# Blockwise triangular substitution in a delta-rule kernel: folded couplings replaced by seven stages over all batches

### Which function is being tuned?

```python
k_n = k / (np.linalg.norm(k, axis=-1, keepdims=True) + 1e-06)
for t in range(S):
    y[:, :, t] = np.einsum('bhd,bhde->bhe', q[:, :, t], state)
    v_old = np.einsum('bhde,bhd->bhe', state, kt)
    state = state + bt[:, :, :, None] * np.einsum('bhd,bhe->bhde', kt, vt - v_old)
# then, on x = y with the heads side by side
x = elu(x @ w_in) @ w_out
x = gelu_sigmoid(x @ w_in2) @ w_out2
```

### Which lines change?

The couple is gone. For each sub-row r of a block, a sweep multiplies the Gram rows by the part of the solution that stands in `u_sb`, VectorE subtracts it from the residual, and a solve multiplies by the diagonal inverse. All four batches go at once, batch b into column quadrant b: four solves and three sweeps in all, one stage in each of the steps 21 to 27; `yT` and `state` follow in steps 28 to 30. In the first block each stage is done in two halves of two batches, with the remaining Gram products (`gramQ`) between them. The mask for keys now also clears what lies right of the sub-diagonal blocks, by two additional `affine_select` instructions on GpSimd at the start. The evacuations of sweeps and solves are four instructions of 32 partitions each, one for each batch.

```diff
-CONSTS_POOL, CONSTS_DVE = 9, 3
+CONSTS_POOL, CONSTS_DVE = 11, 3
...
+ALL = tuple(range(B))
+HALVES = (ALL[:B // 2], ALL[B // 2:])
...
-    groups = [[] for _ in range(2 * B + 2)]
-    for b in range(B):
-        groups[b].append(("couple", b))
-        groups[b + 1].append(("solve", b))
-        groups[b + 5].append(("yT", b))
-        groups[b + 6].append(("state", b))
-    for n in range(B + SUBS - 2):
-        groups[n + 2].append(("sweep", n))
...
+    groups = [[("solve", (0, ALL))]]
+    for r in range(1, SUBS):
+        groups += [[("sweep", (r, ALL))], [("solve", (r, ALL))]]
+    groups += [[("yT", 0), ("yT", 1)], [("yT", 2), ("yT", 3), ("state", 0)], [("state", 1), ("state", 2), ("state", 3)]]
+    return groups
...
-    order += [("gramQ", j) for j in range(4)] + [("couple", 0), ("solve", 0)] + [("gramQ", j) for j in range(4, 8)]
-    for b in range(1, B):
-        order += [("couple", b), ("solve", b), ("sweep", b - 1)]
...
+    order += [("solve", (0, first)), ("solve", (0, second))]
+    for r in range(1, SUBS):
+        order += [("sweep", (r, first)), ("sweep", (r, second)), ("gramQ", 2 * r - 2), ("gramQ", 2 * r - 1),
+                  ("solve", (r, first)), ("solve", (r, second))]
+    order += [("gramQ", 6), ("gramQ", 7)] + [("yT", b) for b in ALL] + [("state", b) for b in ALL]
...
+            nc.gpsimd.affine_select(out=by_block, in_=by_block, compare_op=ALU.is_gt, fill=0.0, base=SUB,
+                                    pattern=[[SUB, SUBS], [0, SUB]], channel_multiplier=-1).then_inc(consts_pool, 1)
+            pool.wait_ge(consts_pool, 7)
+            nc.gpsimd.affine_select(out=by_block, in_=by_block, compare_op=ALU.is_gt, fill=1.0, base=1,
+                                    pattern=[[-SUB, SUBS], [0, SUB]], channel_multiplier=1).then_inc(consts_pool, 1)
...
+                if stage == "solve":
+                    ps, (r, batches) = filled(act, "solve", i, it), i
+                    for b in batches:
+                        last = nc.scalar.copy(u_sb[SUB * r:SUB * r + SUB, b * H:(b + 1) * H, 0:D],
+                                              ps[SUB * b:SUB * b + SUB, 0:HD].rearrange("p (h e) -> p h e", e=D))
                     last.then_inc(slot_read_act, 1)
...
+                    for b in batches:
+                        own = slice(b * H, (b + 1) * H)
+                        before = u_sb[rows, own, 0:D] if it else v_sb[rows, own, :]
+                        last = nc.vector.tensor_tensor(
+                            u_sb[rows, own, 0:D], before,
+                            ps[SUB * b:SUB * b + SUB, 0:HD].rearrange("p (h e) -> p h e", e=D), ALU.subtract)
...
-                if (stage, i) == ("sweep", 1):
+                if (stage, i) == ("place", SUBS - 1):
                     norms("sums", 1)
...
+                    for a in range(H):
+                        for b in batches:
+                            h = b * H + a
+                            right = u_sb[:, h, 0:D] if it or r else v_sb[:, h, :]
+                            last = nc.tensor.matmul(ps[SUB * b:SUB * b + SUB, a * D:(a + 1) * D],
+                                                    tinv_t[:, h, SUB * r:SUB * r + SUB], right, start=True, stop=True)
...
+                    for a in range(H):
+                        for b in batches:
+                            h = b * H + a
+                            last = nc.tensor.matmul(ps[SUB * b:SUB * b + SUB, a * D:(a + 1) * D],
+                                                    gq[0:P - SUB, h, 0, SUB * r:SUB * r + SUB], u_sb[0:P - SUB, h, 0:D],
+                                                    start=True, stop=True)
```

More of the change, by code:

```diff
@@ L51, in column_groups @@
     return groups
-def sweeps_of(n):
-    return [(r, n + 1 - r) for r in range(1, SUBS) if 0 <= n + 1 - r < B]
+ALL = tuple(range(B))
+HALVES = (ALL[:B // 2], ALL[B // 2:])
 LATE = 21
 def make_groups():
-    groups = [[] for _ in range(2 * B + 2)]
-    for b in range(B):
-        groups[b].append(("couple", b))
-        groups[b + 1].append(("solve", b))
-        groups[b + 5].append(("yT", b))
-        groups[b + 6].append(("state", b))
-    for n in range(B + SUBS - 2):
-        groups[n + 2].append(("sweep", n))
-    order = ("state", "yT", "sweep", "solve", "couple")
-    return [sorted(group, key=lambda x: order.index(x[0])) for group in groups]
+    groups = [[("solve", (0, ALL))]]
[3 more added lines that the diff above has]
+    return groups
 GROUPS = make_groups()
@@ L114 @@
 STAGES = [x for s in range(STEPS) for x in SCHEDULE[s]]
-EMPTIED_BY = {"kT": "act", "gram": "dve", "resid": "dve", "couple": "act", "solve": "act", "yT": "dve",
+EMPTIED_BY = {"kT": "act", "gram": "dve", "resid": "dve", "solve": "act", "yT": "dve",
               "state": "dve", "sweep": "dve"}
@@ L127, in make_first_block @@
     order += [("columns", r) for r in column_groups(23)] + [("inverse", 0)] + [("place", n) for n in range(SUBS)]
-    order += [("gramQ", j) for j in range(4)] + [("couple", 0), ("solve", 0)] + [("gramQ", j) for j in range(4, 8)]
-    for b in range(1, B):
-        order += [("couple", b), ("solve", b), ("sweep", b - 1)]
-    order += [("sweep", 3), ("yT", 0), ("sweep", 4), ("yT", 1), ("state", 0), ("sweep", 5), ("yT", 2), ("state", 1),
-              ("yT", 3), ("state", 2), ("state", 3)]
+    first, second = HALVES
+    order += [("solve", (0, first)), ("solve", (0, second))]
[3 more added lines that the diff above has]
+    order += [("gramQ", 6), ("gramQ", 7)] + [("yT", b) for b in ALL] + [("state", b) for b in ALL]
     return order
@@ L167, in first_banks @@
             banks.append(i % 4)
-        elif stage in ("couple", "solve"):
+        elif stage in ("sweep", "solve"):
             banks.append((6, 5, 4, 3)[chain % 4])
@@ L212, in products_of @@
     return int(sum(products(*x) for x in stages))
-FILLERS = {("couple", 0): 20}
+FILLERS = {("solve", (0, HALVES[0])): 20}
 def halves(s):
@@ L255, in g_user_before @@
     return {0: -1, 1: 0, 2: -2}.get(s, s - G_RING + 1)
-def coupled(a):
-    other = a + H // 2
-    return [(0, a, 0, 0), (2, other, 0, 0), (1, a, 1, 0), (3, other, 1, 0), (1, other, 2, 64), (3, a, 2, 64)]
 VCHAIN = 4 + 2 + 4 * (SUB - 3) + 1
@@ L494, in _ @@
                                     pattern=[[1, P]], channel_multiplier=-1).then_inc(consts_pool, 1)
+            by_block = mask[:, 0, :].rearrange("p (i j) -> p i j", j=SUB)
+            pool.wait_ge(consts_pool, 6)
+            nc.gpsimd.affine_select(out=by_block, in_=by_block, compare_op=ALU.is_gt, fill=0.0, base=SUB,
[3 more added lines that the diff above has]
+                                    pattern=[[-SUB, SUBS], [0, SUB]], channel_multiplier=1).then_inc(consts_pool, 1)
             nc.gpsimd.memset(kq_t[:], 0.0).then_inc(consts_pool, 1)
@@ L767, in attention @@
                 if stage == "sweep":
[L769 to L773, removed]
+                    ps, (r, batches) = filled(dve, "sweep", i, it), i
+                    rows = slice(SUB * r, SUB * r + SUB)
+                    for b in batches:
[4 more added lines that the diff above has]
+                            ps[SUB * b:SUB * b + SUB, 0:HD].rearrange("p (h e) -> p h e", e=D), ALU.subtract)
                     last.then_inc(slot_read_dve, 1)
@@ L872, in _ @@
                 attention(stage, i, 0)
-                if (stage, i) == ("sweep", 1):
+                if (stage, i) == ("place", SUBS - 1):
                     norms("sums", 1)
-                if (stage, i) == ("sweep", 5):
+                if (stage, i) == ("sweep", (SUBS - 1, HALVES[0])):
                     norms("reciprocals", 1)
@@ L934, in attention, with of @@
                     return
-                source = {"resid": [], "couple": [], "kT": [], "gram": [("kT", i // 4)], "solve": [("resid", i)] * (it > 0),
-                          "sweep": [("solve", i), ("couple", i)] * (i < B) + [("sweep", i - 1)] * (i > 0),
-                          "yT": [("sweep", i + SUBS - 2)], "state": []}[stage]
+                def of(own):
+                    return next(x for x in table(it).slots if x[0] == "solve" and x[1][0] == SUBS - 1 and own in x[1][1])
+                if stage == "solve":
+                    r, batches = i
+                    source = [("sweep", i)] if r else [("resid", b) for b in batches] * (it > 0)
+                elif stage == "sweep":
+                    source = [("solve", (i[0] - 1, i[1]))]
+                elif stage == "yT":
+                    source = [of(i)]
+                else:
+                    source = [("kT", i // 4)] if stage == "gram" else []
                 if stage == "gram":
@@ L962, in attention @@
                         yield
-                if stage == "couple":
-                    pe.wait_ge(diag_cleared, (it + 1) * SUBS)
+                if stage == "solve":
+                    r, batches = i
                     pe.wait_ge(tinv_ready, (it + 1) * SUBS)
[L967 to L975, removed]
                     if it == 0:
```

(8 more changed lines are left out.)

### What does the profiler show before the change?

The page is one execution under the profiler, slowest core; times in us unless marked ns, Lnnn a source line. Parts: engine busy times, 40 slices in busy tenths (PEclk is TensorE's granted clock), DMA queues, the critical chain, the costliest instruction groups (busy, mean ns, idle before and its releaser), DMA issues.

```text
span 1068.3 us, 24265 instructions
## 1 busy us (share of the span) xinstructions
PE 1018.1 (95%) x10074; PEld 821.8 (77%) x10074; DVE 670.2 (63%) x1584; ACT 481.3 (45%) x774; POOL 74.4 (7%) x38
## 2 busy tenths in 40 slices
PE   5478899899999999999999999999999999999998
PEld 4366677688688888778888778888868888888887
DVE  7966699454778645678745569845559754444433
ACT  5154664753364552354562355373345364333422
POOL 4022101341000020000020000020000000000000
PEclk9699999999999999999999999999999999999999
DMA  7008586667665744957554857554756564477673
GB/s 237 0 5 237 182 267 228 212 198 195 232 182 145 209 133 120 247 166 194 165 138 122 233 163 193 166 161 122 176 170 193 161 181 130 133 223 192 193 192 103
DMA packets 79563, 184.21 MB, mean 172 GB/s; under 512 B 9056, under 2 KB 26464, under 8 KB 79456
## 3 DMA queue, kind: packets, MB, share of 16 engines
q1 hardware_dynamic: 79456, 182.68, 59.1%
HBM read 152.76 MB, written 29.88 MB: 171 GB/s over the span
## 4 chain that ended last, share of the span: by engine, by line
PE 86%; DVE 9%; ACT 2%; issue 2%; DMA 0%; POOL 0%; ACTq 0%; SPq 0%; DVEq 0%
PE y_ps L1068 35%; PE h_ps L1052 34%; PE slot L905 3%; PE slot L1012 3%; PE slot L992 2%; PE slot L958 2%; PE slot L984 1%; PE slot L971 1%; DVE lanes L739 1%; DVE inv_lane L745 1%; PE slot L1022 1%; PE slot L949 1%; DVE g_sb L812 1%; DVE gq L696 1%; DVE g_lo L826 1%
## 5 line engine op out<-in xcount | busy, mean ns | idle before, releaser
L1052 PE MATMUL h_ps<-x_hi,w_hl 128*128 128x512 f32 x1152 | 361.6, 397 | 9.3 <-DVE w_hl L799 5.0
L1068 PE MATMUL y_ps<-g_hi,w_hl 128*128 128x512 f32 x1152 | 366.0, 399 | 0.0
L1052 PEld LDWEIGHTS h_ps<-x_hi,w_hl 128*128 128x128 f32 x1152 | 211.7, 188 | 64.4 <-issue 8.3
L610 ACT CAST g_hi<-g_sb 128x512 fp32r<-128x512 f32 x192 | 119.2, 621 | 289.0 <-DVE g_sb L812 150.3
L1068 PEld LDWEIGHTS y_ps<-g_hi,w_hl 128*128 128x128 f32 x1152 | 210.5, 188 | 49.7 <-issue 6.0
L1068 PE MATMUL y_ps<-g_lo,w_hl 128*128 128x512 f32 x576 | 225.7, 392 | 0.0
L1052 PE MATMUL h_ps<-x_lo,w_hl 128*128 128x512 f32 x576 | 222.2, 393 | 0.0
L826 DVE TENSOR_TENSOR g_lo<-g_sb,g_hi 128x512 fp32r<-128x512 f32 x192 | 132.7, 691 | 85.6 <-ACT g_hi L610 85.1
L817 DVE TENSOR_TENSOR g_sb<-h_ps,e_sb 128x512 f32<-128x512 f32 x96 | 66.3, 690 | 111.9 <-ACT e_sb L605 110.5
L1068 PEld LDWEIGHTS y_ps<-g_lo,w_hl 128*128 128x128 f32 x576 | 108.2, 188 | 24.1
L1052 PEld LDWEIGHTS h_ps<-x_lo,w_hl 128*128 128x128 f32 x576 | 108.2, 188 | 23.3
(11 more groups left out here) (102 smaller groups left out, 858.5 us busy)
## 6 DMA issues: line engine op xcount, KB each, us to landing
w_hl<-w_parts SPq DMA_DIRECT2D x320, 384.0 KB, 3.2
w_parts<-w_hl SPq DMA_DIRECT2D x32, 768.0 KB, 4.5
w_raw<-w_in SPq DMA_DIRECT2D x32, 192.0 KB, 4.4
w_raw<-w_out SPq DMA_DIRECT2D x32, 192.0 KB, 4.4
k_sb<-k_tok SPq DMA_DIRECT2D x6, 768.0 KB, 6.6
kq_t<-q_t SPq DMA_DIRECT2D x12, 384.0 KB, 6.6
v_sb<-v_tok SPq DMA_DIRECT2D x6, 768.0 KB, 7.6
y_out<-out_sb SPq DMA_DIRECT2D x18, 256.0 KB, 3.9
```

What stands on the lines that cost most here:

```text
L610: nc.scalar.copy(g_hi[:, g_buffer(s), :], g_sb[:]).then_inc(g_hi_ready, 1)
L1052: last = nc.tensor.matmul(h_ps[s % 2][:], w_hl[:, 0, ring, w, c * P:(c + 1) * P], x[:, m, c, :], start=(c, n) == order[0], stop=(c, n) == ...
L1068: last = nc.tensor.matmul(y_ps[c][:], w_hl[:, 1, ring, w, cols], g[:, g_buffer(s), :], start=f == 0 and n == 0, stop=f == FC - 1 and n == 2)
```

### How fast was the old version?

| what | before |
|---|---|
| time, median of 3 | 1070.44 us (1070.44 to 1072.21) |
| profiled execution: time, span | 1070.27 us, 1068.3 us |
| TensorE matmul busy | 1018.1 us (95%) |
| VectorE, ScalarE busy | 670.2 us (63%), 481.3 us (45%) |
| chain that ended last | PE 86%, DVE 9%, ACT 2%, issue 2% |
| mean granted clock of TensorE | 0.988 of full speed |

### Faster or slower?

Faster: a run takes 2.2% less time than it did.

The kernel after takes 1048.01 us (median of four runs, 1047.89 to 1048.13) against 1071.0 us before in the same comparison: a ratio of 0.9782, 95% interval 0.977 to 0.9794, 23.0 us faster.

A forecast was written before the change was run, and what follows sets the result against it. TensorE, busy 95% of the span, was taken to bound the kernel. 1070.4 us, less 21 for five steady blocks, less 5 for the first block, plus 1 for the mask, gave about 1045 us, range 1038 to 1055.

The forecast's parts named there:

- A group costs the time of one column quadrant: Steady blocks: a small TensorE group between large products lasts as long as eight matmuls in one quadrant, however many quadrants run.
- Seven groups of 0.82 us: Steady block: four solves and three sweeps of all batches, each alone behind products, 0.82 us each, 5.7 us together.
- The saving of a block: Steady block: couples, solves and sweeps fall from 9.9 us to 5.7, about 4.2 us less.
- Five equal blocks: Five blocks run beside the products, each saving about 4.2 us: 21 us in all.
- 5 us from the first block: First block, standing alone: first couple to next keys falls from 29.3 us to about 24, 5 us less.
- the sum of TensorE time in the three rounds: First block by halves: 4 to 5 us per round, from four groups of 0.7 us and two Gram products.
- The two mask instructions cost about 1 us: Two additional mask instructions on GpSimd may give back about 1 us of the first block's gain.
- The serial order as a danger: Evacuations miss the next group: 1.5 us at six handovers in five blocks, 45 us, ending about 1090; slower had chance 0.05.
- ScalarE's 27 us of relief: Rival explanation tested in the experiments: the gain came with the couple's ScalarE copies going away, about 27 us; no chance given.

### Why was the prediction right?

The prediction said 1045 us and a range of 1038 to 1055; the time was 1048.0. Direction and main mechanism were right. The 3 us that are missing lie in the first block: it was to give 4 us, 5 less 1 for the mask, and gave 0.2. The steady blocks gave 21.8 us where 21 were forecast, and that they agree is partly luck, as two errors in them nearly cancel.

**A group costs the time of one column quadrant, and TensorE is the end of the chain: right, and the main cause.** In a later block, TensorE's chain before has ten groups of couple, solve, sweep, `yT` and state, of 0.84, 1.53, 2.19, 2.20, 1.49, 2.35, 2.69, 2.68, 2.01 and 0.48 us, together 18.5. After, it has seven solves and sweeps of 0.82 us and groups of 3.19, 3.53 and 1.16, together 13.6, which is 4.9 us less; the block is 4.9 us shorter too. With the couple's matmuls alone put back, and nothing for any other engine to do, 13.3 of the 23.0 us came back. Most of the rest lies in six skewed sweeps of 0.68 us becoming three of 0.82, 1.6 us a block; that part is read from the chains and was not put back by itself. With three of the four quadrants left empty the kernel took 1047.5 us instead of 1048.0, and a group 0.80 us instead of 0.82: four batches side by side cost what one does. The Trainium skill, TensorEngine Tiling (Array Packing), under Key Properties, says that tiles operate independently, so that different ones can load weights and multiply in parallel; by that rule, the trace agrees, with 64 instructions in 0.82 us against 16 in 0.80.

**Seven groups of 0.82 us: right.** 5.7 us were forecast and 5.7 measured. The saving of a block was put at 4.2 us and was 4.9. The couples, solves and sweeps before came to 10.3 us rather than 9.9, and the yT and state groups, which now stand two or three together, gave another 0.3.

**Five equal blocks: wrong.** The first of the five gained 1.9 us instead of 4.9. Only in it are the weights still being split, and GpSimd does a 5.4 us power in the middle of its splits; the split behind it ended at 220.6 us in both kernels. Before, the product that needs it began at 221.4 us and did not wait; after, TensorE came earlier and stood idle for 1.7 us, and for 0.8 us at the split ahead of the power. The splits had not moved because the activation ahead of them, which ScalarE without its couple copies had ready 4.0 us earlier, then stood behind the sweep's subtractions and the key-norm sums on VectorE. With the sums and the power two steps earlier alone, the kernel took 1045.4 us, and these waits came to 0.3 us. With five equal blocks of 4.9 us, 24 or 25 us would have been gained there. The forecast took too small a gain for a block (4.2) and too many full blocks (five), and by luck the two errors nearly cancel.

**5 us from the first block: wrong, it gave 1.0.** From the first group to the next keys it took 28.3 us instead of 29.3; a start 0.8 us later left 0.2. The step that failed is the sum of TensorE time in the three rounds, 4 to 5 us each. The first round took 4.9 us, but the second 7.3 and the third 5.4. In the second, TensorE idled for 1.5 us, because a pair of Gram products was put into the PSUM bank that the sweep just before had filled and VectorE had still to empty; behind the gap the granted clock was 0.72 from 64 to 68 us, and the Gram products and the solve there took 1.6 us more than their like in the first round. Over the three rounds TensorE also waited 1.6 us for ScalarE's copies of solves. With the Gram products in other banks the 1.5 us went, but the four runs spread from 1045.8 to 1048.0 us, and in the one profiled a wait of 0.9 us for VectorE at the end of the rounds took the gain, so how much of it reaches the end is not settled. The estimate summed TensorE time and forgot who owns the banks and who empties them.

**The two mask instructions cost about 1 us: right in size where they act.** The first transpose began 0.84 us later. With the two instructions taken out alone it began as early as before, but the kernel took 1047.8 us, which cannot be told from 1048.0: that the start's 0.8 us reach the end is not shown.

**The serial order as a danger: it cost little, but was nearer than argued.** The prediction gave each handover 4.3 us by itself. In the four later blocks TensorE waited for no handover of a solve or sweep. In the first steady block the subtractions held up the activation and, behind it, the splits: that is part of the 2.5 us of waits there. With each solve copied twice by ScalarE, 1.9 us more per solve, the kernel took 1055.7 us: a delay is carried through activation and subtraction into the next handover. ScalarE's 27 us of relief are not the gain: in the kernel before, TensorE waited for ScalarE nowhere from 260 us on, and 36 us of added ScalarE work cost 7.7 us.

### What carries over to other kernels?

Count small packed matmuls by the depth of the fullest column quadrant, not by their number: where one quadrant must work anyway, other batches can ride along almost free, and groups are to be merged until all quadrants are full. (The runs show this for 16 instructions in a quadrant; other depths were not tried.) Before a saving is multiplied by the number of blocks, look for the block that has other work in it: an engine made faster arrives at waits that were hidden until then, and what one engine is relieved of can be used up on the next. In a part that runs alone, check who owns each PSUM bank and who empties it; an idle gap there can cost twice, once as idle time and once as clock, as 1.5 and 1.6 us did here.

### What did the runs show of the hardware?

An instruction of VectorE can end with one of GpSimd. `norm_eps`, on 128 x 32 elements, began at 9.54 us in the kernel after and took 1.88 us; it ended 0.03 us behind GpSimd's last memset, which ended at 11.39 (start, length, engine, instruction, in the two timelines):

```profile
9.54 1.88 DVE L846 TENSOR_SCALAR norm_eps<-norm 128x32 f32<-128x32 f32 x1
```

```profile
10.01 1.38 POOL L493 MEMSET state<- 128x1536 f32 x1
```

Without the two mask instructions the memset ended 0.83 us earlier, and so did `norm_eps`:

```profile
9.31 1.28 DVE L839 TENSOR_SCALAR norm_eps<-norm 128x32 f32<-128x32 f32 x1
```

```profile
9.18 1.38 POOL L486 MEMSET state<- 128x1536 f32 x1
```

In a later block, at 385.77 us and beside no GpSimd work, VectorE's instruction for `norm_eps` took 0.17 us. Not every VectorE instruction is held: two with two inputs, of the same size, took 0.19 us each at 9.09 and 9.31 us, while a memset of GpSimd ran from 6.56 to 10.07. So two small GpSimd instructions at the start moved the whole first block by 0.8 us. The Trainium skill, SBUF — State Buffer, under SBUF: two separate sides, tells of a port pair shared by VectorE and GpSimd that one of them holds for a whole instruction while the other blocks. By that rule, the trace agrees: the two ends lie 0.03 us apart in both kernels, although in the kernel after the wait spans the end of one memset and all of the next.

The granted clock of TensorE fell behind some idle gaps and not behind others. In the first block of the kernel after it was 0.72 from 64 to 68 us, between the levels of 2.4 and 1.2 GHz, behind a gap of 1.48 us; with the Gram products in other banks it was 0.50, the 1.2 GHz level, from 56 to 60 us, behind one of 1.98 us. At 191 us both kernels have a gap of 1.8 us that ends with a weight split. From 192 to 196 us, behind it, the clock was 1.00 before and 0.57 after. What decides it is open, and so is whether it makes the 2.2 us between the runs of one kernel, of which one was profiled.
